# Mixture of experts on one core: the hidden rows turned by VectorE in 32x32 blocks instead of by TensorE, and nine gather buffers instead of four

### Which function is being tuned?

```python
N, D, E, F = (2304, 512, 8, 1024)        # tokens, width, experts, hidden width
for e in range(E):
    for k in range(2):
        mask = top2[:, k] == e
        h = np.maximum(x[mask] @ w1[e], 0.0)
        out[mask] += top2_w[mask, k, None] * (h @ w2[e])
```

### Which lines change?

TensorE no longer turns the hidden rows. VectorE's transpose turns 32x32 blocks; 16 instructions of 32 partitions by 256 columns (8 blocks each) move the whole 128x1024 of layer 1 from one pair of accumulator banks (`wide[1]`) to the other (`wide[0]`), eight before and eight behind the rest of x. ScalarE's Relu and VectorE's maximum in `rest_h` take the place of the relu pass. Layer 1 of a tile now signals once, and layer 1 of the next tile waits for all 16 turns. Layer 2 of tile t-1 comes undivided behind `turn_x`. The ring of gather buffers has 9 places.

```diff
-GB = 4
+GB = 9
+SQ = 32
+NQ = P // SQ
...
-            ps_h = [bank[0], bank[1]]
+            ps_h = [wide[1][:, 0, :], wide[1][:, 1, :]]
...
                 pe.wait_ge(m_xlo, t + 1)
+                if not first:
+                    pe.wait_ge(m_hturned, t)
                 for j in range(2):
-                    if not first:
-                        pe.wait_ge(m_relu, 2 * t - 1 + j)
...
             def expert_step(t, last=False):
                 layer1(t)
-                slot = pe.value_load(tile_slot[0:1, bass.ds(t - 1, 1)], min_val=0, max_val=1)
-                layer2(t - 1, 0, slot, first=isinstance(t, int) and t == 1)
-                turn_h(t, 0)
                 if not last:
                     turn_x(t + 1)
-                layer2(t - 1, 1, slot)
-                turn_h(t, 1)
+                slot = pe.value_load(tile_slot[0:1, bass.ds(t - 1, 1)], min_val=0, max_val=1)
+                layer2(t - 1, slot, first=isinstance(t, int) and t == 1)
...
+            def turn_h(t, part, first=False):
+                if part == 0:
+                    dve.wait_ge(m_h, t + 1)
+                    if not first:
+                        dve.wait_ge(m_hlo, 2 * t)
+                for i in range(2 * part, 2 * part + 2):
+                    for q in range(NQ):
+                        ins = nc.vector.transpose(
+                            wide[0][SQ * q:SQ * (q + 1)].rearrange("p s (c n b) -> p (s c) n b", c=4, n=NQ)[:, :, i],
+                            wide[1][SQ * i:SQ * (i + 1)].rearrange("p s (c n b) -> p (s c) n b", c=4, n=NQ)[:, :, q])
+                if part:
+                    ins.then_inc(m_hturned, 1)
...
-                nc.vector.tensor_tensor(hT[:, 1, cs, :], wide[0][:, half, :].rearrange("p (c i) -> p c i", c=4),
-                                        hT[:, 0, cs, :].bitcast(F32), ALU.subtract).then_inc(m_hlo, 1)
+                nc.vector.scalar_tensor_tensor(out=hT[:, 1, cs, :], in0=wide[0][:, half, :].rearrange("p (c i) -> p c i", c=4),
+                                               scalar=0.0, in1=hT[:, 0, cs, :].bitcast(F32),
+                                               op0=ALU.max, op1=ALU.subtract).then_inc(m_hlo, 1)
...
-                for j in range(2):
-                    dve.wait_ge(m_h, 2 * t + j + 1)
-                    if not first:
-                        dve.wait_ge(m_hturned, 2 * t - 1 + j)
-                    nc.vector.tensor_scalar(h_sb[:, 512 * j:512 * (j + 1)], bank[j][:], 0.0, None,
-                                            ALU.max).then_inc(m_relu, 1)
-                rest_h(t, 0)
+                turn_h(t, 0, first)
                 if not last:
                     rest_x(t + 1)
+                turn_h(t, 1, first)
+                rest_h(t, 0)
                 rest_h(t, 1)
...
             def expert_step(m, u, first=False):
                 t = GB * m + u
                 last = t if isinstance(t, int) else 0
-                lead_h(t, 0)
                 if last < MT - 1:
                     lead_x(t + 1)
                 if last < MT - 2:
                     fetch(t + 2, m + (u + 2) // GB, (u + 2) % GB)
                 if not first:
                     store_y(t - 1)
+                lead_h(t, 0)
                 lead_h(t, 1)
```

More of the change, by code:

```diff
@@ L123, in build @@
         early.close()
-        REST = GB * ROW + 4 * GN + GT * D + 2 * D
+        REST = 9 * D + 4 * GN
         rest = sb("rest", [P, REST])
@@ L170, in build @@
         aval = part(TT * MT).bitcast(FP16).rearrange("p (s a) -> p s a", s=2 * TT)
+        at[0] = max(at[0], GB * ROW + D)
         cand_room = part(MT * (E - 1))
@@ L176, in build @@
         xg = later(D)
-        h_sb = later(F)
         y_sb = later(D)
         assert at[0] <= REST, at[0]
[L182 to L186, removed]
+        at[0] = 0
+        ya = [later(D) for _ in range(GT)]
+        yb = [later(D) for _ in range(GT)]
         sg = [later(GN) for _ in range(2)]
         h2 = [later(GN) for _ in range(2)]
-        out_sb = [later(D)] + out_late
-        assert at[0] <= GB * ROW + F + 2 * D, at[0]
+        out_sb = [later(D) for _ in range(GT)]
+        assert at[0] <= REST, at[0]
         tcmp = cand_room[0:1, 0:MT * (E - 1)].rearrange("p (t e) -> p t e", t=MT)
@@ L264, in build @@
         m_h = sem("m_h")
-        m_relu = sem("m_relu")
         m_hturned = sem("m_hturned")
@@ L471, in _ @@
             mm.then_inc(r_ids, 1)
-            ps_h = [bank[0], bank[1]]
+            ps_h = [wide[1][:, 0, :], wide[1][:, 1, :]]
             ps_y, ps_x = bank[2], bank[3]
-            ps_ht = wide[0]
             def split3(dst, lhs, c, w_hi_at, w_lo_at, first, last):
@@ L507, in layer1 @@
                 pe.wait_ge(m_xlo, t + 1)
+                if not first:
+                    pe.wait_ge(m_hturned, t)
                 for j in range(2):
-                    if not first:
-                        pe.wait_ge(m_relu, 2 * t - 1 + j)
                     for c in range(DC):
                         a = slot * (2 * EW) + (ROOM + c * F + j * 512)
-                        mm = split3(ps_h[j][:], xT, c, wslice(a), wslice(a + EW), c == 0, c == DC - 1)
-                    mm.then_inc(m_h, 1)
@@ L516, in layer2 @@
-            def layer2(t, half, slot, first=False):
-                if half == 0 and not first:
+                        mm = split3(ps_h[j], xT, c, wslice(a), wslice(a + EW), c == 0, c == DC - 1)
+                mm.then_inc(m_h, 1)
+            def layer2(t, slot, first=False):
+                if not first:
                     pe.wait_ge(m_ycopied, t)
[L519 to L524, removed]
@@ L526, in turn_h @@
-            def turn_h(t, half, first=False):
-                pe.wait_ge(m_relu, 2 * t + half + 1)
-                if not first:
[L529 to L533, removed]
+                for half in range(2):
+                    pe.wait_ge(m_hlo, 2 * t + half + 1)
+                    for c in range(4 * half, 4 * half + 4):
+                        a = slot * (2 * EW) + (ROOM + D * F // P + c * D)
+                        mm = split3(ps_y[:], hT, c, wslice(a), wslice(a + EW), c == 0, c == HC - 1)
@@ L535, in expert_step @@
+                mm.then_inc(m_y, 1)
             def expert_step(t, last=False):
                 layer1(t)
-                slot = pe.value_load(tile_slot[0:1, bass.ds(t - 1, 1)], min_val=0, max_val=1)
-                layer2(t - 1, 0, slot, first=isinstance(t, int) and t == 1)
-                turn_h(t, 0)
                 if not last:
                     turn_x(t + 1)
-                layer2(t - 1, 1, slot)
-                turn_h(t, 1)
+                slot = pe.value_load(tile_slot[0:1, bass.ds(t - 1, 1)], min_val=0, max_val=1)
@@ L547, in _ @@
             layer1(0, first=True)
-            turn_h(0, 0, first=True)
             turn_x(1)
-            turn_h(0, 1, first=True)
             expert_step(1)
@@ L555, in _ @@
             slot = pe.value_load(tile_slot[0:1, MT - 1:MT], min_val=0, max_val=1)
-            layer2(MT - 1, 0, slot)
-            layer2(MT - 1, 1, slot)
+            layer2(MT - 1, slot)
             before = E * (EW // CH)
@@ L903, in lead_h @@
             def lead_h(t, half):
-                act.wait_ge(m_hturned, 2 * t + half + 1)
-                nc.scalar.copy(hT[:, 0, 4 * half:4 * half + 4, :],
-                               wide[0][:, half, :].rearrange("p (c i) -> p c i", c=4)).then_inc(m_hhi, 1)
+                act.wait_ge(m_hturned, t + 1)
+                nc.scalar.activation(hT[:, 0, 4 * half:4 * half + 4, :],
+                                     wide[0][:, half, :].rearrange("p (c i) -> p c i", c=4), ACT.Relu).then_inc(m_hhi, 1)
             act.wait_ge(z_out, 16 * (MT - FULL))
```

### Where does the old version spend its time?

How to read it: one execution, slowest core, us unless ns; L and a number is a source line. 1 busy time by engine, 2 the same in 40 slices (tenths; PEclk the granted TensorE clock), 3 DMA queues, 4 the chain that set the end, 5 groups by cost and what they waited for, 6 DMA issues and landing times.

```text
span 1192.2 us, 19341 instructions
## 1 busy us (share of the span) xinstructions
PE 1124.6 (94%) x6316; PEld 980.6 (82%) x6317; DVE 409.6 (34%) x699; ACT 294.0 (25%) x675; POOL 483.3 (41%) x335
## 2 busy tenths in 40 slices
PE   6999169995999999999999998999999999999998
PEld 5998158884888888888888878999999999999997
DVE  5887532221222222222222224332332423323322
ACT  5888102111112111111121112221121211211211
POOL 6882143368574838392968318610010010100000
PEclk9999579998999999999999999999999999999999
DMA  8998268874242424242434222220020020200000
GB/s 253 305 305 238 80 206 266 279 207 134 78 138 83 130 74 143 82 134 77 141 119 127 89 87 80 89 60 21 1 80 0 8 71 0 79 0 0 27 1 27
DMA packets 61965, 128.74 MB, mean 108 GB/s; under 512 B 12368, under 2 KB 20560, under 8 KB 61936
## 3 DMA queue, kind: packets, MB, share of 16 engines
q0 software_dynamic: 18128, 64.42, 18.7%
q1 hardware_dynamic: 31568, 41.65, 10.5%
q10 hardware_dynamic: 12240, 22.29, 5.6%
HBM read 94.21 MB, written 34.11 MB: 108 GB/s over the span
## 4 chain that ended last, share of the span: by engine, by line
PE 83%; DMA 9%; POOL 4%; DVE 2%; issue 1%; ACT 1%; SPq 0%; POOLq 0%; ACTq 0%; DVEq 0%
PE bank L480 11%; PE bank L482 11%; PE bank L481 11%; PE bank L584 4%; PE bank L586 4%; PE bank L585 4%; PE wide L584 4%; PE wide L586 4%; PE wide L585 4%; DMA rest<-xrows,ids 4%; DMA xsort<-rest 3%; PE wide L602 3%; PE wide L603 3%; PE wide L442 3%; PE wide L604 3%; PE wide L531 2%
## 5 line engine op out<-in xcount | busy, mean ns | idle before, releaser
L1001 POOL TENSOR_TENSOR wts<-stage,cfs 128x1024 fp32r<-128x1024 f32 x82 | 156.0, 1903 | 130.5 <-PE bank L482 119.1
L1003 POOL TENSOR_TENSOR wts<-stage,wts 128x1024 fp32r<-128x1024 f32 x82 | 196.5, 2397 | 6.4
L480 PE MATMUL bank<-wts,xin 128*128 x344 | 142.1, 413 | 14.9 <-POOL wts L1003 12.0
L773 DVE TENSOR_TENSOR hid<-wide,hid 128x512 fp32r<-128x512 f32 x86 | 59.4, 691 | 268.4 <-ACT hid L905 268.4
L480 PE MATMUL bank<-wts,hid 128*128 x344 | 140.3, 408 | 0.3 <-ACT rest L914 0.3
L905 ACT CAST hid<-wide 128x512 fp32r<-128x512 f32 x86 | 50.5, 587 | 365.4 <-PE wide L531 340.8
L481 PE MATMUL bank<-wts,xin 128*128 x344 | 138.2, 402 | 0.0
L482 PE MATMUL bank<-wts,xin 128*128 x344 | 138.2, 402 | 0.0
L482 PE MATMUL bank<-wts,hid 128*128 x344 | 136.6, 397 | 0.0
L481 PE MATMUL bank<-wts,hid 128*128 x344 | 135.8, 395 | 0.0
L1078 POOL DMA_INDIRECT rest<-ysort,posi x36 | 34.3, 954 | 249.8 <-PE bank L567 240.1
(11 more groups left out here) (124 smaller groups left out, 1879.0 us busy)
## 6 DMA issues: line engine op xcount, KB each, us to landing
stage<-wexp POOLq DMA_DIRECT2D x64, 512.0 KB, 4.1
xsort<-rest SPq DMA_DIRECT2D x43, 256.0 KB, 4.1
ysort<-rest ACTq DMA_DIRECT2D x43, 256.0 KB, 2.0
rest<-xsort ACTq DMA_DIRECT2D x42, 256.0 KB, 3.2
stage<-wffn POOLq DMA_DIRECT2D x18, 512.0 KB, 4.0
arena<-vt SPq DMA_DIRECT2D x24, 260.0 KB, 4.8
arena<-kt SPq DMA_DIRECT2D x24, 256.0 KB, 3.6
arena<-qt SPq DMA_DIRECT2D x24, 192.0 KB, 4.6
```

What stands on the lines that cost most here:

```text
L480: pe.matmul(dst, lhs[:, 0, c, :], w_hi_at, start=first, stop=False)
L773: nc.vector.tensor_tensor(hT[:, 1, cs, :], wide[0][:, half, :].rearrange("p (c i) -> p c i", c=4), hT[:, 0, cs, :].bitcast(F32), ALU.subtr ...
L1001: nc.gpsimd.tensor_tensor(hi, stage[u][:], cvec(K_ONE, 1).to_broadcast([P, CH]), ALU.mult).then_inc(w_hi, 1)
L1003: nc.gpsimd.tensor_tensor(lo, stage[u][:], hi.bitcast(F32), ALU.subtract).then_inc(w_lo, 1)
```

### How long did it take before?

| what | value |
|---|---|
| time, median of three runs | 1194.18 us (1191.57 to 1205.56) |
| profiled execution: time, span | 1193.81 us, 1192.2 us |
| busy over the span | TensorE matmul 94%, VectorE 34%, ScalarE 25%, GpSimd 41% |
| gathers, first to last issue on GpSimd | 152.57 to 249.94 us, 43 of them, 0.94 us each; DMA engines 84 to 87% busy from 164 to 260 us |
| splitting the third expert's weights on GpSimd | 250.91 to 294.70 us |
| VectorE relu, 128x512 from an accumulator (L781) | 691 ns each, 86 of them |
| VectorE product, 128x384 from an accumulator (L812) | 554 ns each |

### What was predicted before the run?

VectorE's loop of turns was to bound each expert tile in TensorE's place, GpSimd the first ten. From 1194 us, 8 came off for 33 tiles gaining 0.25 each and 9 for the gathers: 1177 us, range 1152 to 1222.

### Did it help?

New time over old: 1.099, so slower.

The changed kernel takes 1314.89 us (1314.20 to 1317.52, four runs) against 1194.53 us: 1.099 times the time before, 95% interval 1.093 to 1.105. It was to be 1177 us.

The account below looks back on a forecast made before the run.

Parts of the forecast that it names:

- TensorE is bound before, and without its turns a tile would need 11.67 us: Expert stage: TensorE's chain has no gap at 12.55 us a tile; less 0.88 for two groups of turns, 11.67 us.
- The turns now stand in a loop with layer 1, and VectorE ends the wait: Expert stage: layer 1 of the next tile waits until VectorE has emptied both accumulators; a tile gains 0.25 us.
- Turns start 0.36 us apart, so the loop is 12.3 us: VectorE's turns of 256 columns: 0.34 us between starts from overlapping operations of 512 columns, 0.36 allowed for turning.
- The sum of the loop, 12.3 us: One expert tile: 5.62 + 0.1 + 16 x 0.36 + 0.61 + 0.2 = 12.3 us.
- The ring saves 9 us: Gathers: nine buffers end the 98 us of gathers perhaps 8 to 10 us sooner, mostly shortening TensorE's 12.0 us stall.
- The strongest way to the other side: VectorE's turns don't overlap: at 0.45 us a tile takes 13.7 us, 40 us more, less 9: 1225 us.
- the slower side: Whole kernel: slower by over 2%, chance 0.23.

### Why was the prediction wrong?

The main cause is a loop with one accumulator pair in it. Layer 1 of a tile can't start before VectorE has turned the whole of the tile before, and that took 8.95 us (wake-ups and the rest of x included), while TensorE had 6.1 us of other work. TensorE therefore stood 2.73 us in every tile from the third on, 117.3 us in all, and its clock fell to the lower level behind that wait in 23 of 41 tiles. With a second pair of accumulators, so that nobody waits for the turns at once, and with turns exactly as long, the kernel took 1154.3 us instead of 1314.9.

- *TensorE is bound before, and without its turns a tile would need 11.67 us.* Right: 12.55 us before, 11.68 us in each kernel in which the wait was gone (two pairs of accumulators, half the turns, or four turns of 128 partitions; the last two leave work out).
- *The turns now stand in a loop with layer 1, and VectorE ends the wait.* Right, and it is the mechanism of the loss. I saw it and put its size wrong: a tile was to take 12.3 us and gain 0.25, and it took 14.65 us or more.
- *Turns start 0.36 us apart, so the loop is 12.3 us.* This is the step that failed. I took the overlap of two VectorE operations of 128 partitions (starts 0.61 us apart, 0.69 long) for a property of VectorE. It belongs to operations that start in the same group of 32 partitions as the one before them. Each of the 16 turns writes another group than the turn before it, and they started 0.475 us apart. With the same 16 turns each writing the group that it reads, they started 0.35 us apart within a group, close to what I had put, and a tile took 12.95 us (1206.7 us in all). So even turns that overlap their neighbours within a group leave the tile 0.4 us longer than the 12.55 before. Changing one thing at a time, half of the columns is worth 0.134 us of the 0.475, copying instead of turning 0.033, and writing SBUF instead of an accumulator 0.02; that these add up was not tested.
- *The sum of the loop, 12.3 us.* The turns add 16 x (0.475 - 0.36) = 1.8 us. The rest of x doesn't overlap either (0.73 instead of 0.61), which adds 0.1. The wake-ups are 0.30 and 0.27 us where I had 0.1 and 0.2, which adds 0.3. The slower first matmul behind a wait adds 0.1. So 12.3 becomes 14.6, and 14.65 was measured.
- *The clock.* Missing altogether. The one long stand before (12.0 us, and a granted clock of 0.57 over the 15 us around its end) was in my table, but I priced only the wait itself. The 23 tiles of the longer kind lost another 16.19 - 14.65 = 1.54 us each, 35 of the 120 us. In all runs waits of 0.59 and 1.02 us a tile cost no clock; at 2.20 us it fell in 10 of 41 tiles, at 2.42 in 14, at 2.73 in 23 (21 with four buffers), at 2.99 in 27. The tiles grow with the wait, from 12.5 to 14.9 us, and no run separates the two.
- *The ring saves 9 us.* In the kernel before, right, partly by luck. With nine buffers alone it took 1178.1 instead of 1192.7 us, but about 8 us of that lie in stages that the gathers don't touch and seem to go with the place of the buffers in SBUF. The ring itself is worth about 9.8 us. The way there was another than I had put: the gathers took 36 us less (97.4 to 61.5), not 8 to 10. The DMA engines, 86% busy at 262 GB/s before, went to 98% at 356 GB/s, so 85% was no limit. But GpSimd then waited 22.2 us for a free slot and began the third expert's weights only 9.5 us sooner (241.5 instead of 250.9), and the first two tiles became 4.9 us longer. Beside the slow tiles the ring gave nothing (1312.8 us with four buffers, 1314.9 with nine): a stall of TensorE on weights can't be saved where TensorE comes later than the weights anyway. I added a gain that holds only at the pace of the old tiles.
- *The strongest way to the other side: turns that don't overlap, 0.45 us each, 13.7 us a tile, 1225 us.* This was what happened, and I gave all of the slower side 0.23. Even so it would have been 90 us short: the turn is 0.475, the wake-ups are longer, and the clock is not in it.

The balance of the expert stage (681.2 against 562.7 us, +118.5), from layer 1 to layer 1: the first tile is 7.9 us longer (18.7 for 10.8). Each of the next 41 takes 15.52 us in the mean instead of 12.56, 2.96 more, together 121.3: two groups of turns less on TensorE (-0.88), the wait and what goes with it (14.65 instead of 11.68, +2.97), the clock (1.54 in 23 of 41 tiles, +0.86). The stand at the third expert (14.7 us with its slow clock) is gone. What lies behind the last layer 1 is 4.0 us longer: TensorE waits 3.7 us there for the turned rows. The 4.8 us before the experts are scatter between executions and not the change: the first gather came at 152.5 us in a run of the changed kernel with copies for turns, and at 156.8 us in the old kernel with nine buffers.

### What carries over to other kernels?

Work moved off the engine that sets the time helps only as far as that engine doesn't come to wait for it: count the other engine's chain against the work left to cover it, and if it is longer, give the producer a second accumulator before shortening the chain. Price a chain of many small VectorE operations by a pair of the same partition pattern, not of the same size, and read at the first wait that it creates whether TensorE's clock falls. Check that a gain on a stall is still there at the pace that the other half of the change brings, and compare the stages that an edit doesn't touch: moved buffers alone may change them.

### What did the runs show that I had not expected?

- VectorE's turns of 256 columns last 0.441 us on 128 partitions and 0.466 on 32 with a change of group. So 16 instructions cost 4.8 times what four do: (3.79 + 3.85) against (0.80 + 0.78) us for the same number of elements.
- A wait of 2.2 us in tiles of 14 us lowers the clock only in some tiles, nearly always each fourth, and a wait of 1.0 us in tiles of 12.95 in none of them.
- Ten runs have a feed-forward part of 470.4 to 471.0 us, the two with a larger `rest` tile in SBUF 464.3 and 464.4, by matmuls that start 1.6% closer together. As far as the edits show, nothing in that part of the program differs but where its buffers lie.
- A signal on each turn delays the next by 0.017 us, 18 us over the kernel with the clock (1333.3, one execution, against 1314.9).
- With the turned rows in SBUF, the rest of h took up to 2.9 us instead of 0.69 in some tiles, 1.33 in the mean, while GpSimd was splitting weights. Why was not tested, and it lay off the path, for TensorE's wait was 2.42 us in all tiles. One of them:

```profile
511.44 2.03 DVE L769 SCALAR_TENSOR_TENSOR hid<-rest,hid 128x512 fp32r<-128x512 f32 x1 [0.70 <-ACT hid L898]
```
